# Two PSUM banks in turn: the order of the fp32r records in a PE-bound kernel

## The diff under test

A new helper issues the six records of two products so that they alternate between two neighbouring banks: first hi x lo into bank 0 and bank 1, then lo x hi into both, then hi x hi into both. The second products of phase 1, the shares of phase 2 and the first products of phase 1 use it. `product` in phase 2 keeps `three`. The wait of a chunk's first slot for both parts of `uv` now stands ahead of all six records. The number of records, their operands and the semaphore counts are the same.

```diff
+            def three_by_two(banks, left, right, first=True, final=True, done=None):
+                for n, (hi, lo) in enumerate(((0, 1), (1, 0), (0, 0))):
+                    for b in range(2):
+                        last = nc.tensor.matmul(PS[:, banks + b, 0:CW], left[b][hi], right[b][lo],
+                                                start=first and n == 0, stop=final and n == 2)
+                        if done is not None and n == 2:
+                            last.then_inc(done, 1)
+                return last
+
             def first_product(c, f):
...
-                for q in range(2):
-                    if f == 0:
-                        pe.wait_ge(uv_lo_done, 2 * c + (q + 1))
-                    three(PS[:, set_ + q, 0:CW], G_hi[:, q, fs], G_lo[:, q, fs],
-                          *(part[:, q, :] for part in uv_split(c)), done=ab_done)
+                if f == 0:
+                    pe.wait_ge(uv_lo_done, 2 * c + 2)
+                three_by_two(set_, [(G_hi[:, q, fs], G_lo[:, q, fs]) for q in range(2)],
+                             [tuple(part[:, q, :] for part in uv_split(c)) for q in range(2)], done=ab_done)
             def second_product(c, f):
...
-                    for t in range(KT):
-                        w = slice(f * D + t * P, f * D + (t + 1) * P)
-                        last = three(PS[:, 2 * s + t, 0:CW], wo1_hi[:, w], wo1_lo[:, w], g_hi[:, i, s, :], g_lo[:, i, s, :],
-                                     first=(f == 0), final=(f == FT - 1))
+                    w = [slice(f * D + t * P, f * D + (t + 1) * P) for t in range(KT)]
+                    last = three_by_two(2 * s, [(wo1_hi[:, w[t]], wo1_lo[:, w[t]]) for t in range(KT)],
+                                        [(g_hi[:, i, s, :], g_lo[:, i, s, :])] * KT, first=(f == 0), final=(f == FT - 1))
                     last.then_inc(y1_done, 1)
...
(share, phase 2: the same edit with wo2_hi, wo2_lo)
```

More of the change, by code:

```diff
@@ L591, in share @@
                 pe.wait_ge(lo2_done, 4 * q + n + 1)
[L592 to L595, removed]
+                w = [slice((2 * p + i) * D + t * P, (2 * p + i) * D + (t + 1) * P) for t in range(KT)]
+                last = three_by_two(2 * s, [(wo2_hi[:, w[t]], wo2_lo[:, w[t]]) for t in range(KT)],
+                                    [(g_hi[:, i, s, :], g_lo[:, i, s, :])] * KT,
+                                    first=first and p == 0, final=final and p == NPAIR - 1)
                 last.then_inc(y2_done, 1)
```

## What the kernel has to compute

```
X   = real(fft2(x[b]))              # x: 2 x 3008 x 256, over rows and columns
x1  = X.reshape(6016, 256)
h   = x1 @ w_in1                    # 256 -> 2048
g   = max(h, 0) + alpha * min(h, 0)
x2  = g @ w_out1                    # 2048 -> 256
h   = x2 @ w_in2                    # 256 -> 2048
out = (h * sigmoid(h)) @ w_out2     # 2048 -> 256
```

## The kernel as it stood

| what | value |
|---|---|
| time, median of 3 runs | 949.47 us (948.64 to 949.66) |
| the profiled execution's own time | 949.76 us |
| its span | 947.9 us |
| PE busy | 936.1 us (99%), 4028 matmuls |
| PE weight loads busy (they overlap the matmuls) | 757.9 us (80%) |
| DVE / ACT / POOL busy | 556.4 / 584.0 / 648.8 us |
| DVE busy in the stretch from 60 to 200 us (phase 1) | 127.53 of 140 us |
| granted PE clock | 1.00 in every stretch asked for |
| share of the chain that ended last that is PE | 94%, of it 31% each for the three lines of `three` |

### Profiler output for the unedited kernel

The page is one execution under the profiler, slowest core; times in us unless marked ns, Lnnn a source line. Parts: engine busy times, 40 slices in busy tenths (PEclk is TensorE's granted clock), DMA queues, the critical chain, the costliest instruction groups (busy, mean ns, idle before and its releaser), DMA issues.

```text
span 947.9 us, 11634 instructions
## 1 busy us (share of the span) xinstructions
PE 936.1 (99%) x4028; PEld 757.9 (80%) x4028; DVE 556.4 (59%) x835; ACT 584.0 (62%) x1004; POOL 648.8 (68%) x591
## 2 busy tenths in 40 slices
PE   7999999999999999999999999999999999999998
PEld 3578888888688888888888888888888888888886
DVE  5899899887498898897433343343343334433322
ACT  4676667767376676676666556556556555555454
POOL 4778899878298898688578557546655755665443
PEclk9999999999999999999999999999999999999999
DMA  8511100100310100200300200110020011001001
GB/s 281 182 56 47 44 1 1 45 25 0 83 50 24 55 22 12 99 1 1 121 11 1 87 1 1 43 44 1 1 88 1 0 44 44 1 1 44 0 1 44
DMA packets 25009, 38.19 MB, mean 40 GB/s; under 512 B 6537, under 2 KB 20233, under 8 KB 24196
## 3 DMA queue, kind: packets, MB, share of 16 engines
q1 hardware_dynamic: 24950, 37.44, 12.1%
HBM read 25.07 MB, written 12.35 MB: 39 GB/s over the span
## 4 chain that ended last, share of the span: by engine, by line
PE 94%; DVE 0%; issue 0%
PE PS L503 31%; PE PS L504 31%; PE PS L505 31%; PE PS L484 2%; DVE y L1004 0%; DVE a_sb L1048 0%
## 5 line engine op out<-in xcount | busy, mean ns | idle before, releaser
L1326 POOL TENSOR_TENSOR g_lo<-h,g_hi 128x502 fp32r<-128x502 f32 x192 | 246.5, 1285 | 197.3 <-ACT g_hi L862 193.6
L1316 POOL TENSOR_TENSOR g_lo<-h,g_hi 128x502 fp32r<-128x502 f32 x192 | 250.4, 1325 | 76.0 <-ACT g_hi L829 75.1
L503 PE MATMUL PS<-g_lo,wo_hi 128*128 128x502 f32 x768 | 299.4, 390 | 0.4 <-issue 0.4
L504 PE MATMUL PS<-g_hi,wo_lo 128*128 128x502 f32 x768 | 298.9, 389 | 0.0
L505 PE MATMUL PS<-g_hi,wo_hi 128*128 128x502 f32 x768 | 297.6, 387 | 0.0
L824 ACT ACTIVATE PS<-h,slope 128x502 f32<-128x502 f32 x192 | 123.5, 675 | 77.4 <-DVE h L1056 77.4
L503 PEld LDWEIGHTS PS<-g_lo,wo_hi 128*128 128x128 f32 x768 | 144.5, 188 | 31.6 <-issue 1.1
L505 PEld LDWEIGHTS PS<-g_hi,wo_hi 128*128 128x128 f32 x768 | 144.6, 188 | 30.5
L504 PEld LDWEIGHTS PS<-g_hi,wo_lo 128*128 128x128 f32 x768 | 144.2, 188 | 29.2
L848 ACT ACTIVATE h<-h 128x502 f32<-128x502 f32 x144 | 89.2, 620 | 107.9 <-DVE h L1088 103.9
L862 ACT ACTIVATE g_hi<-h 128x502 fp32r<-128x502 f32 x192 | 119.9, 625 | 53.9 <-PE PS L505 44.5
(11 more groups left out here) (127 smaller groups left out, 1161.6 us busy)
## 6 DMA issues: line engine op xcount, KB each, us to landing
x_scratch<-y SPq DMA_DIRECT2D x12, 502.0 KB, 2.6
out_dram<-y SPq DMA_DIRECT2D x12, 502.0 KB, 3.5
xin<-xfold_dram SPq DMA_DIRECT2D x4, 1032.0 KB, 8.5
stage<-w_out_dram SPq DMA_DIRECT2D x16, 256.0 KB, 2.8
w_raw<-w_in_dram SPq DMA_DIRECT2D x8, 256.0 KB, 8.6
xin<-xfold_dram SPq DMA_DIRECT2D x2, 975.6 KB
trig_sb<-trig_dram SPq DMA_DIRECT2D x2, 754.0 KB, 16.0
x_even_raw<-x_scratch SPq DMA_DIRECT2D x3, 502.0 KB, 3.5
```

Of the source, the lines that this page charges most:

```text
L503: nc.tensor.matmul(dst, a_hi, b_lo, start=first, stop=False, skip_group_check=more)
L504: nc.tensor.matmul(dst, a_lo, b_hi, start=False, stop=False, skip_group_check=more)
L1316: nc.gpsimd.tensor_tensor(g_lo[:, i, s, :], h[:, i, s, :], g_hi[:, i, s, :].bitcast(F32), ALU.subtract).then_inc(lo1_done, 1)
L1326: nc.gpsimd.tensor_tensor(g_lo[:, i, s, :], h[:, i, s, :], g_hi[:, i, s, :].bitcast(F32), ALU.subtract).then_inc(lo2_done, 1)
```

## On the chip

About level: a run takes 0.3% more time than it did.

The changed kernel takes 951.85 us (median of 9 runs, 951.31 to 952.78) against 949.0 us for the kernel before on the same chip (9 runs). The ratio is 1.003, 95% interval 1.0021 to 1.0038: 0.3% slower, just outside the range given.

What follows compares the result with a forecast made beforehand. The prediction took PE, busy for 99% of the span, to bound the kernel; 2,880 records times about zero, with DVE's 0.45 us shift hidden, gave 949.4 us, between 946.0 and 951.5 us.

Steps and rivals of the forecast that it cites:

- A change of bank gains nothing.: PE's record starts in the old order: 0.22 and 0.23 us apart within a bank, 0.23 us where the bank changes.
- So the sum on PE is 2,880 times about zero.: PE, second and first products: 2,880 of 4,028 records reordered, none removed, each step's time changing by about zero.
- The later end of the first bank is hidden.: DVE's chain after a slot's first bank: starts 0.45 us later, hidden by some 3 us of slack before PE needs the banks.
- The strongest way to slower: DVE busy early in phase 1: 0.45 us reaches PE in a tenth of 96 slots, 4.3 us, 953.8 us; slower: chance 0.15.
- The way to faster: PE's steps: steady alternation hides all 0.017 us overhead per step, gaining 49 us, time about 900 us; faster: chance 0.17.

## Looking back

### Why the prediction was wrong

The forecast was no change, 949.4 us in a range of 946.0 to 951.5 us; the kernel took 951.85 us, 0.3% slower.

The main cause is the order of the operands, not the banks. Weights and moving operands go to PE in another order, the moving rows start at different offsets in SBUF, and PE's step from record to record in phase 1 rises from 226.5 ns to 227.8 ns in the even chunks (0, 2, 4, which read `uv_even`) and 228.5 ns in the odd ones (which read `uv_odd`). That is 2.9 us over 96 slots, of which phase 2 gives back 0.4 us. In the kernel before, 12 slots of phase 1 (216 records) took 48.92 us. With the banks alternating but the operands in the old order, they took the same 48.92 us; with the operands in the new order but three records in a row to each bank they took 49.20 us (even) and 49.36 us (odd), as in the changed kernel.

- *"A change of bank gains nothing."* Right. Alternation alone gave a ratio of 1.0000 (0.9984 to 1.0016) and the same 48.92 us.
- *"So the sum on PE is 2,880 times about zero."* This step failed: the term measured 2.5 us, 0.9 ns for each of the 2,880 records that the change touches. It priced the new order by the old order's changes of bank, as if the bank were all that changed, and left out that the operand order changes too. It also read single steps off starts rounded to 10 ns, while the forecast itself noted that 0.7 ns per record would pass 0.2%. The old trace could not give the new order's step, but it could have warned that equal records do not step alike: at the same granted clock and without waits they took 226.5 ns in phase 1 and 228.1 ns (61.58 us for 270 records) in an odd chunk of phase 2.
- *The later end of the first bank is hidden.* Right, with its size. In the slot that the forecast read, DVE starts 1.34 us after the first record where it started 0.88 us after it, 0.46 us later against 0.45 forecast, and 3.2 us of slack remain. Where DVE is pressed the slack is smaller than the forecast's 3 us (1.28 us in one such slot), but there DVE reads the bank long after its end, so the shift does not reach it. PE waits for that chain once, for 0.6 us, as before.
- *The strongest way to slower*, a tenth of the slots passing that delay on to PE for 4.3 us, did not happen. The slower outcome came by a cause that was not named, so the 0.15 given to slower rested on another mechanism.
- *The way to faster*, alternation hiding the 17 ns by which each step exceeds the 209 ns of 502 columns at 2.4 GHz, did not happen. The granted clock was 1.00 over both spans, so the clock is not part of it.

That offsets and order act together is shown by one layout: with all moving rows of phase 1 on multiples of 64 bytes, old and new order took the same 49.04 us, and the difference between the chunks was gone, although the weights still came in different orders. By which rule an offset and an order make a step stays open; the sizes go both ways and no kernel here varied the addresses of phase 1's weights.

The Trainium skill's page "TensorE: Matmul & The Clock Gate" (section "Back-to-back issue gap") gives N / 2.4 + 2.5 ns for the gap between isolated warm matmuls, an estimate of 211.7 ns for 502 columns. No stretch read here comes near that: with a weight load per record the steps in phase 1 averaged 226.5 to 228.5 ns, so the measured step is the one to use.

### What to carry to other kernels

Where PE is busy for 99% of the span, one nanosecond per record is 4 us in 4,028 records, so measure its step over hundreds of records before and after a reorder instead of assuming that equal records cost the same. To find which half of a reorder matters, permute destinations and operands separately, even where a term then lands in the wrong sum. PE, which already ran almost without waits, did not profit here from alternating accumulation banks; don't count on such a gain without a measurement. Where the operands' rows are packed at odd offsets, read the effect of a new layout or order on every phase that shares the buffers.

### What was unexpected in the hardware

PE's steps show nothing of what DVE does at the time. In the changed kernel DVE's `a_sb` came 3.04 us after a slot's first record in one slot of an odd chunk and 1.58 us after it in another. Timeline of PE and of DVE at these two slots (each slot's first record and the next slot's):

```profile
137.50 0.38 PE L514 MATMUL PS<-uv_odd,G_hi 128*128 128x502 f32 x1
141.59 0.39 PE L514 MATMUL PS<-uv_odd,G_hi 128*128 128x502 f32 x1
162.18 0.38 PE L514 MATMUL PS<-uv_odd,G_hi 128*128 128x502 f32 x1
166.27 0.39 PE L514 MATMUL PS<-uv_odd,G_hi 128*128 128x502 f32 x1
```

```profile
140.54 0.73 DVE L1056 SCALAR_TENSOR_TENSOR a_sb<-mid,g_mid,PS 128x502 f32<-128x502 f32 x1
163.76 0.73 DVE L1056 SCALAR_TENSOR_TENSOR a_sb<-mid,g_mid,PS 128x502 f32<-128x502 f32 x1
```

Both slots take 4.09 us, although DVE reads PSUM 1.46 us later in the one than in the other: no contention with DVE shows in the step. The slots of chunks 1 and 5 that another slot follows bear this out: they take 4.09 to 4.10 us at even `f` and about 4.13 us at odd `f`, with `a_sb` anywhere from 1.34 to 3.30 us after the first record.

The start offset of the moving rows moves the step by itself. With the new order and all moving rows of phase 1 at one common offset, 216 records took 49.04 us on multiples of 64 bytes, 49.28 us at 8 bytes past them (1.1 ns more for each record) and 48.96 us at 32 bytes (0.4 ns less). The Trainium skill's page "SBUF — State Buffer" (section "Specifications (TRN2)") gives lines of 16 bytes and a penalty for each crossing to a new line. The count of lines alone does not tell these cases apart: a row of 2,008 bytes touches 126 such lines whether it starts 0, 8 or 32 bytes past a multiple of 64, and the three steps differ.
